# One chunk's output factors made a step earlier and turned apart, and one weight piece loaded earlier

## The diff under test

`FACTORS` becomes 4 for all chunks; for chunk 2 it was 5. So VectorE makes chunk 2's factors behind its low part of step 7 and no longer behind that of step 8. Their turn stays where it was, behind step 8, and is now apart from them; for the chunks from 5 on nothing is moved. The last operation of the factors counts up a semaphore of its own, `factors_made`, and the turn waits on it. GpSimd waits on it too, before it weighs chunk 3's values (`weigh_v(3)`). On the load queue, piece 7 comes directly behind piece 6; before, it stood behind the stores and loads of chunk 2's factors. It still waits until piece 4's low part is made.

```diff
-FACTORS = {n: 5 if n == 2 else 4 for n in range(2, STEPS)}
+FACTORS = 4
...
+        factors_made = sem("factors_made")
...
             load_piece(6)
+            load_piece(7)
             sp.wait_ge(exp_done, 8)
             load_z(5)
             factors_by_feature(2)
-            load_piece(7)
...
             split_low(3, 2)
             split_low(4)
+
+            pool.wait_ge(factors_made, 1)
             weigh_v(3)
             cut_z(4)
             split_low(5)
...
-                chain.done(V.scalar_tensor_tensor(by, by, 1.0, spread(dn, HD), ALU.add, ALU.mult))
+                V.scalar_tensor_tensor(by, by, 1.0, spread(dn, HD), ALU.add, ALU.mult).then_inc(factors_made, 1)
 
             def turn_factors(n):
                 r = n % RING
-                chain.wait()
+                dve.wait_ge(factors_made, ord_feat(n))
...
-                        if k == FACTORS[n] + 1 and n == STEPS - 1:
+                        if k == FACTORS + 1 and n == STEPS - 1:
                             turn_factors(n)
...
-                        if k == FACTORS[n] and by_feature(n):
+                        if k == FACTORS and by_feature(n):
                             factors(n)
-                            if n < STEPS - 1:
+                            if BATCH < n < STEPS - 1:
                                 turn_factors(n)
+                        if k == FACTORS + 1 and n == BATCH:
+                            turn_factors(n)
```

## The program it belongs to

```python
# attention, per batch and head, over 768 tokens t (head dim 40, 8 heads, 2 batches)
m_new = maximum(f[t] + m, i[t])
f_stab, i_stab = exp(f[t] + m - m_new), exp(i[t] - m_new)
C = f_stab * C + i_stab * outer(v[t], k[t])
n = f_stab * n + i_stab * k[t]
y[t] = sigmoid(o[t]) * (C @ q[t]) / maximum(abs(n @ q[t]), 1.0)
# first layer: x is (1536, 320), w_in (320, 2048), w_out (2048, 320)
h = x @ w_in
x = (h - tanh(h)) @ w_out
# four experts, w1 (4, 320, 1024), w2 (4, 1024, 320)
p = probs / (probs.sum(-1, keepdims=True) + 1e-09)
out = sum(p[:, e:e+1] * (maximum(x @ w1[e], 0) @ w2[e]) for e in range(4))
```

## Where the time went without the edit

| what | before |
| --- | --- |
| measured, median of 3 (lowest to highest) | 587.54 us (586.01 to 588.02) |
| the profiled execution's own time | 587.47 us |
| its span | 585.5 us |
| TensorE matmul busy in the span | 580.1 us (99%) |
| weight loads of TensorE | 528.4 us (90%) |
| VectorE busy | 224.9 us (38%) |
| ScalarE busy | 200.8 us (34%) |
| GpSimd busy | 128.6 us (22%) |
| granted clock of TensorE | full in all slices |
| load of chunk 2's denominators by token (L449) | issued at 34.1 us, 2.4 us to landing |

### Its profile

The page is one execution under the profiler, slowest core; times in us unless marked ns, Lnnn a source line. Parts: engine busy times, 40 slices in busy tenths (PEclk is TensorE's granted clock), DMA queues, the critical chain, the costliest instruction groups (busy, mean ns, idle before and its releaser), DMA issues.

```text
span 585.5 us, 8970 instructions
## 1 busy us (share of the span) xinstructions
PE 580.1 (99%) x3658; PEld 528.4 (90%) x3658; DVE 224.9 (38%) x449; ACT 200.8 (34%) x399; POOL 128.6 (22%) x102
## 2 busy tenths in 40 slices
PE   9999999999999999999999999999999999999997
PEld 8898999999998888899999999999999999999997
DVE  6656756565555333413231313131313132322222
ACT  5765645565544555511123211123211111111111
POOL 4886423333100444400004400004300000000000
PEclk9999999999999999999999999999999999999999
DMA  7977855663210123310002300001000000001011
GB/s 261 344 250 233 319 128 164 167 171 97 59 39 1 50 99 100 108 42 0 1 1 99 100 1 0 1 1 49 2 1 1 1 0 1 1 0 46 1 45 46
DMA packets 39054, 44.33 MB, mean 76 GB/s; under 512 B 21190, under 2 KB 31686, under 8 KB 39014
## 3 DMA queue, kind: packets, MB, share of 16 engines
q1 hardware_dynamic: 38912, 43.71, 23.5%
q10 hardware_dynamic: 102, 0.05, 0.0%
HBM read 39.02 MB, written 4.73 MB: 75 GB/s over the span
## 4 chain that ended last, share of the span: by engine, by line
PE 94%; DVE 2%; DMA 1%; ACT 1%; issue 1%; SPq 0%; DVEq 0%; ACTq 0%
PE bank L1316 11%; PE bank L1315 11%; PE bank L1317 11%; PE bank L1371 10%; PE bank L1370 10%; PE bank L1369 9%; PE bank L1318 5%; PE bank L1319 5%; PE bank L1341 4%; PE bank L1342 3%; PE bank L1343 3%; PE bank L1113 2%; PE bank L1350 2%; PE bank L1349 2%; PE bank L1156 1%; PE bank L1144 1%
## 5 line engine op out<-in xcount | busy, mean ns | idle before, releaser
L1089 DVE SCALAR_TENSOR_TENSOR g_lo<-bank,g_hi 128x512 fp32r<-128x512 f32 x96 | 66.3, 691 | 253.5 <-ACT g_hi L812 253.5
L812 ACT ACTIVATE g_hi<-bank 128x512 fp32r<-128x512 f32 x96 | 57.5, 599 | 269.8 <-PE bank L1319 269.7
L1371 PE MATMUL bank<-w_all,g_lo 128*128 128x320 f32 x384 | 118.7, 309 | 0.0
L1370 PE MATMUL bank<-w_all,g_hi 128*128 128x320 f32 x384 | 118.5, 309 | 0.0
L1316 PE MATMUL bank<-x_lo,w_all 128*128 128x512 f32 (+2 forms) x318 | 118.2, 372 | 0.0
L1369 PE MATMUL bank<-w_all,g_hi 128*128 128x320 f32 x384 | 118.2, 308 | 0.0
L1315 PE MATMUL bank<-x_hi,w_all 128*128 128x512 f32 (+2 forms) x318 | 117.9, 371 | 0.0
L1317 PE MATMUL bank<-x_hi,w_all 128*128 128x512 f32 (+2 forms) x318 | 117.0, 368 | 0.0
L597 POOL TENSOR_TENSOR w_all<-w_raw,w_all 128x1408 fp32r<-128x1408 f32 x16 | 51.7, 3231 | 192.5 <-ACT w_all L684 192.5
L1369 PEld LDWEIGHTS bank<-w_all,g_hi 128*128 128x128 f32 x384 | 72.1, 188 | 3.7
L1370 PEld LDWEIGHTS bank<-w_all,g_hi 128*128 128x128 f32 x384 | 72.1, 188 | 3.7
(11 more groups left out here) (161 smaller groups left out, 661.1 us busy)
## 6 DMA issues: line engine op xcount, KB each, us to landing
w_raw<-in_w SPq DMA_DIRECT2D x24, 704.0 KB, 4.2
zb<-z SPq DMA_DIRECT2D x10, 512.0 KB, 5.4
feat<-in_feat SPq DMA_DIRECT2D x10, 512.0 KB, 5.0
tok<-in_tok SPq DMA_DIRECT2D x10, 484.0 KB, 5.3
spare<-xg SPq DMA_DIRECT2D x8, 256.0 KB, 2.7
out<-arena SPq DMA_DIRECT2D x12, 160.0 KB, 1.9
fb<-f SPq DMA_DIRECT2D x16, 80.0 KB
xg<-feat SPq DMA_DIRECT2D x16, 80.0 KB
```

Source lines behind the costliest of these rows:

```text
L812: A(g_hi[:, b, 0:N], h_ps[b][:, 0:N], ACT.Relu).then_inc(ghi_ready, 1)
L1089: V.scalar_tensor_tensor(g_lo[:, b, 0:N], h_ps[b][:, 0:N], 0.0, g_hi[:, b, 0:N].bitcast(F32), ALU.max, ALU.subtract).then_inc(g_ready, 1)
L1370: mm(out, g_hi[:, b, t], low_w, start=False, stop=False)
L1371: last = mm(out, g_lo[:, b, t], high_w, start=False, stop=stop)
```

## Forecast, written ahead of the run

The prediction took TensorE to set the pace and its idle time to bound the gain. Its two waits for chunk 3, 0.7 + 0.4 = 1.1 us, came off 587.54 us to give 586.4 us, 8 chances in 10 between 585.3 and 587.6 us.

## Timing with the edit

Change in run time: -0.34%.

The changed kernel takes 584.98 us (median of 9, 584.63 to 585.66). The kernel before took 586.74 us over nine runs, 0.8 us less than the 587.54 us of the first three of them. The ratio is 0.9966 (95% interval 0.9954 to 0.9977): 2.0 us faster, 1.3 to 2.7 us by the interval. One execution of the kernel before in the series of the experiments, of 596.66 us at a granted clock of 0.983, was slow and is left out of the ratios.

What follows compares the result with a forecast made beforehand.

Steps and rivals of the forecast that it cites:

- chunk 3's waits: TensorE's waits for chunk 3's output rows, 0.7 us, and its state, 0.4 us; both should go, 1.1 us together.
- the factors cost a little over 1 us in their new place: VectorE's factors one step sooner, at about 37.4 us, where GpSimd stands still until they are made; a little over 1 us.
- their input is there in time: The factors' input, issued at 34.1 us and landing 2.4 us later, is there when they start at about 37.4 us.
- in time in which it had been idle: GpSimd's delay of about 1 us for chunk 3's values lies in its idle time.
- The turn: The factors' turn, a step later, costs about 0.5 us, perhaps held up by GpSimd's split of piece 5.
- the gain reaches the end: After the first 70 us TensorE has no gap that could swallow the 1.1 us, so the gain should last.
- bringing piece 7 forward buys no time by itself: ScalarE's 3.5 us wait for piece 7 is off the path, as TensorE works through chunk 4's attention matmuls without a gap.
- the upper bound: TensorE's idle time where the change acts bounds the gain, so a large one isn't to be had.
- faster by over 0.3%: Outcome class for the whole kernel, given a chance of 0.17, against 0.79 for within 0.3% and 0.04 for slower.
- the base: The time of the kernel before, 587.54 us, from which the forecast took 1.1 us.

## Looking back

### Why the prediction was right on chunk 3's waits and wrong on the gain's size

**Main cause.** The time came from an overlap of VectorE and GpSimd that ended. In the kernel before, VectorE made chunk 2's factors while GpSimd split piece 5, and two small operations (a maximum on 128x8 and the gate over the denominator on 128x320) took 1.71 and 1.39 us. Alone they take 0.17 and 0.49 us. That is 2.4 us of VectorE's time directly ahead of chunk 3's sums, and it came out again as TensorE waiting for chunk 3's output rows and its state (1.41 us with a small gap ahead of them). It also held back piece 7 of the weights, which stood behind the factors' transfers on the load queue, and through it chunk 4's output rows (0.44 us). The proof is the kernel before with nothing moved and GpSimd merely held until the factors were made: the two operations fell to 0.18 and 0.49 us, the time to 584.93 us (ratio 0.9972, 0.9962 to 0.9982; the change has 0.9966, 0.9954 to 0.9977), and TensorE's stretch from the scores of chunk 3 to those of chunk 5 from 25.31 to 23.47 us, where the changed kernel has 23.46. Moving the factors a step earlier was one way out of the overlap, and not needed once GpSimd was held.

**Right: what bounds, and which waits go.** The forecast said that the factors cost a little over 1 us in their new place, that their input is there in time, and that both waits of TensorE for chunk 3 vanish. The four operations took from 36.93 to 38.06 us, chunk 3's sums began directly behind TensorE's inter-chunk matmuls, and both waits are gone. GpSimd stood 1.09 us for the factors in time in which it had been idle, as forecast. The turn, which was forecast to be perhaps held up by GpSimd's split, took 0.50 us beside it and was not.

**Right: the gain reaches the end.** Behind the scores of chunk 5 all traced executions take 522.7 to 522.9 us, and TensorE's wait list has nothing there that could take the gain back.

**Wrong: the waits' size.** The forecast added the listed waits for chunk 3 to 0.7 + 0.4 = 1.1 us. That part measured 1.41 us (12.24 to 10.83 us between the scores of chunks 3 and 4). A listed wait counts from the recorded end of the last matmul, 0.28 us long, though the next one can start after 0.12 us. So the end of the wait for the rows gave 0.80 us and not the 0.65 us of the trace's own count, and one of 0.16 us, at the down matmuls that needed VectorE's low part of step 9, was in no list; the wait for the state was sized rightly (0.38 us against 0.4). The remaining 0.06 us lie in the turn's own matmuls. A part of the waiting thus hides in "busy": between the scores of chunks 3 and 5 TensorE's busy time fell from 24.14 to 23.43 us with the same matmuls.

**Wrong: that bringing piece 7 forward buys no time by itself.** The forecast read ScalarE's 3.5 us of waiting for piece 7 as wholly off the path, since TensorE showed no gap while it lasted. The price fell due later. ScalarE made the tanh of the layer's step 12 only behind piece 7, at 55.40 us (51.04 us after the change), chunk 4's sums started behind that step, and TensorE's turn of chunk 4 came late by a gap of 0.27 us that no wait list shows. The forecast's sum put this term at nothing. With piece 7 moved alone, TensorE's stretch from the scores of chunk 4 to those of chunk 5 fell from 13.07 to 12.64 us: 0.43 us, by the trace; the timed ratio of that kernel, 0.9994 (0.9981 to 1.0007), can't show so little.

**The two parts don't add up.** With the factors early and piece 7 left in its old place in the queue, the stretches are 10.83 and 12.64 us, the same as with both. Sooner factors let the queue reach piece 7 at 45.88 us and not at 49.13 us (2.4 us sooner, counted from the scores of chunk 3), and that suffices. So the piece's move is a second way to 0.43 us that the factors' part already brings.

**Wrong: the upper bound, and so the range.** "The bound on the gain is the idle time of TensorE" took the idle time from busy time, which here leaves out 0.71 us of waiting. With 1.85 us in place of 1.1 the chance of faster by over 0.3% (1.8 us) should have been about even. The other part of the miss in microseconds is the base: 587.54 us was the median of three runs, and nine gave 586.74 us.

**On GpSimd's part.** VectorE's two slow operations each read two operands from SBUF, began 0.11 to 0.35 us after an instruction of GpSimd, and ended 0.03 us (the short one) or 0.34 us (the longer one) behind its end: with GpSimd's wait taken out of the changed kernel, the first took 0.66 us and ended 0.03 us after GpSimd's multiplication. The reciprocal between them, with one operand, kept its 0.20 us each time. The Trainium skill ("SBUF — State Buffer", section "Who interferes with whom") says that VectorE instructions with two SBUF inputs contend with a GpSimd instruction that reads SBUF, that the port pair they share is an exclusive lock, and that issue order decides who blocks. The traces agree, with 1.71 us beside a GpSimd instruction of 1.81 us and 0.66 us beside one of 0.74 us. Even with that overlap the early place kept most of the gain (585.80 us, 0.27 us lost at TensorE), as what GpSimd runs there is shorter (0.74 and 1.09 us against 1.81 and 1.27 us) and TensorE takes up chunk 3's scores only at 40.6 us.

**Left open.** The kernel with the factors part alone was timed at 0.9980 (0.9969 to 0.9991), less than its stretches say, and the two intervals don't tell it from the full change. The traces show no difference in these stretches. The split of the gain into 1.41 and 0.44 us rests on one trace of each kernel.

### What to carry to other kernels

A short VectorE operation that takes many times its usual length should be read against GpSimd's timeline: if both sit on SBUF operands, with two of them for VectorE, ordering the two engines by one semaphore, without moving work, can be worth as much as a new schedule, as it was here. When waits of TensorE are summed for an estimate, measure between two starts of the same matmuls and subtract the usual spacing, since listed waits and idle shares can be too small by the overlap of the records. And an engine's wait under which TensorE stays busy may still cost later: follow what the engine had queued behind it to the next result that TensorE needs.

### What the runs showed that was not expected

The kernel's start varies more than the effect of some of its parts: TensorE reached the scores of chunk 3 between 36.44 and 37.33 us in six traced executions, and no kernel differs from another ahead of that point in what it does. From there on the stretches repeat within 0.02 us wherever the mechanism is the same: 12.24 and 12.22 us with the old factors, 10.83 us in all three kernels where the factors ran alone, 12.64 us (once 12.63) in the second stretch of every kernel but the one before.

That splitting one piece later by GpSimd (from 40.69 us, on a start that was 0.78 us earlier) costs nothing at TensorE was expected; that it makes the old schedule as good as the new one was not.
